# Regrouping the token products and reordering the engines' work in the first six chunks of a three-stage float32 kernel

## What was changed

The four token units of the head move from chunks 2, 3, 4 and 5 to chunks 4 and 5, two each, by the same table as in the other chunks: one stands before the key-value product, the other behind the transpose of x. TensorE transposes the keys before it makes the scores. ScalarE makes the high part of the transposed x before the sines, and splits token weights at the end of its chunk. VectorE makes the low part of the transposed x before it multiplies by cosine and sine. GpSimd makes `z_lo` of chunk c-1 in chunk c, behind the scaling of keys and queries, where it made that of chunk c-2 ahead of them. The split of the channel weights moves from chunk 6 to chunk 4, and parts 7 to 11 of the token weights are split one or two chunks earlier. Chunks from 6 on are otherwise as they were.

```diff
--- before.py
+++ after.py
@@ -44,12 +44,11 @@
 
 
 
-FIRST_UNITS = (None, None, (0, 0), (0, 1), (0, 2), (0, 3))
 UNITS = (((0, 4), (0, 5)), ((1, 0), (1, 1)), ((1, 2), (1, 3)), ((1, 4), (1, 5)), ((2, 0), (2, 1)), ((2, 2), (2, 3)))
 
 TILE_OF_SLOT = ((-1, 1, 2), (0, 0, 0), (0, 0, 1), (0, 0, 2), (0, 1, 0), (0, 1, 1))
 
-SPLITS = ((0, 1), (2, 3), (4,), (5,), (), (6,), (7,), (8, 9), (10, 11)) + ((),) * (BATCH * CHUNKS)
+SPLITS = ((0, 1), (2, 3), (4,), (5,), (), (6, 7), (8, 9), (10, 11)) + ((),) * (BATCH * CHUNKS)
 PASSES = ((0, 0), (0, 1), (1, 0))
 TOKEN_HALVES = (slice(0, 64), slice(64, P))
 
@@ -432,16 +431,18 @@
 
             pe.wait_ge(const_made, 4)
             for c in range(CHUNKS):
+                ya, yb = units(-1, c)
+                turn_k(c)
                 scores(c)
-                turn_k(c)
                 if c == 1:
                     pe.wait_ge(theta_lo, 1)
                 if c:
                     angles(c - 1, 0)
+                token_mix(ya)
                 keys_values(c)
                 attend(c)
-                token_mix(FIRST_UNITS[c])
                 transpose_x(c)
+                token_mix(yb)
             angles(CHUNKS - 1, 0)
             for b in range(BATCH - 1):
                 for c in range(CHUNKS):
@@ -629,14 +630,17 @@
                 if c:
                     whole_turns(c - 1)
                 copy_x(c)
+                xT_high(c)
+                if c:
+                    sines(c - 1)
+                keep_xT(c)
+                if c:
+                    z_high(c - 1)
+                if c == CHUNKS - 2:
+                    act.wait_ge(ch_in, 16)
+                    act.activation(WC[0][:], raw_ch[:], ACT.Copy).then_inc(ch_hi, 1)
                 for i in SPLITS[c]:
                     tok_high(i)
-                if c:
-                    sines(c - 1)
-                xT_high(c)
-                if c:
-                    z_high(c - 1)
-                keep_xT(c)
 
             for b in range(BATCH - 1):
                 for c in range(CHUNKS):
@@ -652,9 +656,6 @@
                     copy_x(g)
                     xT_high(g)
                     keep_xT(g)
-                    if g == CHUNKS:
-                        act.wait_ge(ch_in, 16)
-                        act.activation(WC[0][:], raw_ch[:], ACT.Copy).then_inc(ch_hi, 1)
                     for i in SPLITS[g]:
                         tok_high(i)
 
@@ -825,9 +826,9 @@
                     reduce_angle(c - 1)
                 decay_queries(c + 1)
                 update_state(c)
+                xT_low(c)
                 if c:
                     multiply_z(c - 1)
-                xT_low(c)
             for b in range(BATCH - 1):
                 for c in range(CHUNKS):
                     g = (b + 1) * CHUNKS + c
@@ -967,13 +968,15 @@
             pool.wait_ge(theta_hi, 1)
             pool.tensor_tensor(WT[1][:], raw_theta[:], f(WT[0][:]), ALU.subtract).then_inc(theta_lo, 1)
             for c in range(CHUNKS):
-                if c > 1:
-                    z_low(c - 2)
                 scale_keys(c + 1)
                 scale_queries(c + 1)
+                if c:
+                    z_low(c - 1)
+                if c == CHUNKS - 2:
+                    pool.wait_ge(ch_hi, 1)
+                    pool.tensor_tensor(WC[1][:], raw_ch[:], f(WC[0][:]), ALU.subtract).then_inc(ch_lo, 1)
                 for i in SPLITS[c]:
                     tok_low(i)
-            z_low(CHUNKS - 2)
             for b in range(BATCH - 1):
                 for c in range(CHUNKS):
                     g = (b + 1) * CHUNKS + c
@@ -985,9 +988,6 @@
                     if g + 1 < ALL:
                         scale_keys(g + 1)
                         scale_queries(g + 1)
-                    if g == CHUNKS:
-                        pool.wait_ge(ch_hi, 1)
-                        pool.tensor_tensor(WC[1][:], raw_ch[:], f(WC[0][:]), ALU.subtract).then_inc(ch_lo, 1)
                     for i in SPLITS[g]:
                         tok_low(i)
             z_low(ALL - 1)
```

## The computation

```python
# stage 1: recurrent attention with a decay for each key column
for t in range(S):
    state = alpha[:, :, t, :, None] * state + np.einsum('bhd,bhe->bhde', k[:, :, t], v[:, :, t])
    y[:, :, t] = np.einsum('bhd,bhde->bhe', q[:, :, t], state)
x = y.transpose(0, 2, 1, 3).reshape(B, S, H * D)
# stage 2: rotation by learned angles, mixing over tokens, mixing over channels
theta = x @ w_theta
zr, zi = x * np.cos(theta), x * np.sin(theta)
u = x + np.einsum('ts,bsd->btd', w_tok_r, zr) + np.einsum('ts,bsd->btd', w_tok_i, zi)
x = u + np.maximum(u @ w_ch, 0.0)
# stage 3: gated unit with a spatial mix
h = np.maximum(x @ w_in, 0.0)
u, v = h[..., :512], h[..., 512:]
v_n = (v - mean(v)) / np.sqrt(var(v) + 1e-06)
out = (u * (np.einsum('ts,bsd->btd', w_spatial, v_n) + b_spatial[None, :, None])) @ w_out
```

## Where the time went without the edit

| quantity | value |
|---|---|
| median of 3 runs | 617.98 us |
| profiled execution, its own time | 617.66 us |
| its span | 615.9 us |
| PE busy | 584.6 us (95%) |
| PEld busy | 554.0 us (90%) |
| DVE busy | 362.0 us (59%) |
| ACT busy | 223.8 us (36%) |
| POOL busy | 258.3 us (42%) |
| granted TensorE clock, mean | 0.994 |

### Profiler output for the unedited kernel

The page is one execution under the profiler, slowest core; times in us unless marked ns, Lnnn a source line. Parts: engine busy times, 40 slices in busy tenths (PEclk is TensorE's granted clock), DMA queues, the critical chain, the costliest instruction groups (busy, mean ns, idle before and its releaser), DMA issues.

```text
span 615.9 us, 11166 instructions
## 1 busy us (share of the span) xinstructions
PE 584.6 (95%) x4608; PEld 554.0 (90%) x4608; DVE 362.0 (59%) x565; ACT 223.8 (36%) x410; POOL 258.3 (42%) x205
## 2 busy tenths in 40 slices
PE   3798889999999999999987999999999999999998
PEld 3687879999999999999987978998999899989997
DVE  4889777685777876768733247737233723372132
ACT  2655554443443433434432125513131323142210
POOL 6755596653353544533513027336113621362130
PEclk9899999999999999999999999999999999999999
DMA  8733112152221321412033081200220020002002
GB/s 316 268 130 122 65 65 70 61 168 66 95 74 65 103 88 43 168 65 89 15 107 112 26 293 68 77 1 2 77 78 2 0 78 1 0 1 78 0 2 78
DMA packets 20259, 49.54 MB, mean 80 GB/s; under 512 B 1648, under 2 KB 15216, under 8 KB 19696
## 3 DMA queue, kind: packets, MB, share of 16 engines
q1 hardware_dynamic: 20208, 48.81, 23.2%
HBM read 39.37 MB, written 9.44 MB: 79 GB/s over the span
## 4 chain that ended last, share of the span: by engine, by line
PE 82%; DVE 7%; POOL 5%; ACT 3%; issue 3%; DMA 1%; SPq 0%; DVEq 0%; POOLq 0%; ACTq 0%
PE psY L410 20%; PE psF L507 8%; PE psS L507 8%; PE psC L429 7%; PE psC L392 5%; PE psS L485 5%; PE psF L475 5%; PE psF L485 3%; PE psS L343 3%; PE psS L495 3%; PE psF L495 3%; PE psF L371 3%; PE psS L475 3%; PE psF L376 2%; PE psF L355 2%
## 5 line engine op out<-in xcount | busy, mean ns | idle before, releaser
L947 POOL TENSOR_TENSOR z_lo<-cos_sin,z_hi 128x768 fp32r<-128x768 f32 x24 | 45.1, 1880 | 114.4 <-ACT z_hi L597 114.4
L1012 POOL TENSOR_TENSOR gated_lo<-u_gated,gated_hi 128x384 fp32r<-128x384 f32 x32 | 32.4, 1012 | 125.4 <-ACT gated_hi L697 125.3
L410 PE MATMUL psY<-tok_r_hi,z_hi 128*128 128x384 f32 x144 | 52.3, 363 | 6.6 <-POOL z_lo L947 3.8
L746 DVE TENSOR_TENSOR_SCAN akq<-akq,rtotal 128x516 f32<-128x516 f32 x24 | 52.0, 2167 | 0.7
L930 POOL TENSOR_TENSOR akq<-akq,after 128x512 f32<-128x512 f32 x24 | 45.1, 1880 | 7.7 <-DVE after L737 5.8
L410 PE MATMUL psY<-tok_i_lo,z_hi 128*128 128x384 f32 x144 | 48.3, 335 | 0.0
L410 PE MATMUL psY<-tok_i_hi,z_lo 128*128 128x384 f32 x144 | 48.3, 335 | 0.0
L410 PE MATMUL psY<-tok_r_hi,z_lo 128*128 128x384 f32 x144 | 48.2, 335 | 0.0
L410 PE MATMUL psY<-tok_i_hi,z_hi 128*128 128x384 f32 x144 | 48.2, 335 | 0.0
L410 PE MATMUL psY<-tok_r_lo,z_hi 128*128 128x384 f32 x144 | 48.1, 334 | 0.0
L697 ACT ACTIVATE gated_hi<-u_gated 128x384 fp32r<-128x384 f32 x32 | 16.8, 525 | 81.0 <-DVE u_gated L885 81.0
(11 more groups left out here) (141 smaller groups left out, 1721.7 us busy)
## 6 DMA issues: line engine op xcount, KB each, us to landing
akq<-akq SPq DMA_DIRECT2D x23, 770.0 KB, 4.5
v<-v_in SPq DMA_DIRECT2D x24, 192.0 KB, 4.7
x_dram<-u_f SPq DMA_DIRECT2D x8, 576.0 KB, 3.8
x_raw<-x_dram SPq DMA_DIRECT2D x4, 1152.0 KB, 5.8
out<-ot SPq DMA_DIRECT2D x24, 192.0 KB, 1.9
raw_tok_r<-w_tok_rT SPq DMA_DIRECT2D x6, 384.0 KB, 7.5
raw_tok_i<-w_tok_iT SPq DMA_DIRECT2D x6, 384.0 KB, 8.2
raw_sp<-w_spT SPq DMA_DIRECT2D x1, 2304.0 KB, 9.0
```

The lines of the kernel that those rows point to most:

```text
L410: mm = pe.matmul(psY[:, j, 0:HALF], Z[s][l][:, q, tile(j)], W[m][:, s, half(h)], start=(s == 0 and q == 0 and n == 0), stop=(s == CHUNKS - ...
L746: dve.tensor_tensor_scan(ALPHA[s], ALPHA[s], rtotal[:, 1:], rtotal[:, 0:1], ALU.mult, ALU.add).then_inc(decayed, 1)
L947: pool.tensor_tensor(Z[c][1][:], trigs[g % 2][:], f(Z[c][0][:]), ALU.subtract).then_inc(z_lo, 1)
```

## Timing with the edit

New time over old: 1.0135, so slower.

The kernel after takes 626.43 us (median of 4 runs, 625.32 to 627.73), the kernel before 617.89 us beside it: a ratio of 1.0135, with a 95% interval of 1.011 to 1.016, or 8.3 us more on 618. The profiled execution took 626.28 us with a span of 624.6 us, 8.7 us longer than that of before, and a mean granted clock of 0.986 where it was 0.994.

What follows compares the result with a forecast made beforehand. VectorE was taken to bound chunks 1 to 3, TensorE everything from chunk 4. Winning 1.7 us early and giving back 0.5 left 1.2 us less, 616.8 us; the stated prediction was 616.9 us, between 614.3 and 620.8.

Steps and rivals of the forecast that it cites:

- only the head matters: Whole kernel: from about 87 us on TensorE's work stays the same, 13.93 us a chunk; before, chunk 7's first unit starts at 86.81.
- VectorE sets the pace in chunks 1 to 3: Chunks 1 to 3 of the head: TensorE has little to do; VectorE waits 1.93 us for the turns of chunk 1.
- the scores of chunk 4 end 1.7 us earlier: Start of chunk 4: the earlier low part of the transposed x brings the scores' end, formerly 49.3 us, forward by 1.7 us.
- eat some: Early head: weight splits at ScalarE's chunk end, and `z_lo` and splits on GpSimd, take back an unsized part of the gain.
- chunks 4 to 6 take 38.0 us: Chunks 4 to 6: TensorE limits, 12.15 us each plus 1.56 us of angles in chunk 5; 38.0 us against 37.5 before.
- gave back 0.5 us: Chunks 4 to 6: units formerly hidden in chunks 2 and 3 are hidden no more, costing 0.5 us of the 1.7 won.
- The way to the other side that I named, the clock: Chunk 4: a dip to 0.50 after TensorE idles doubles about 4 us of work, giving 620.8 us; slower had chance 0.27.

## Afterwards

### Why the prediction was wrong

The prediction was 616.9 us, between 614.3 and 620.8, most likely no change; the kernel became 8.3 us slower, by a ratio of 1.0135 (1.011 to 1.016).

**That only the head matters, and that the start of the first unit of chunk 7 gives the time: right.** It moved from 86.81 to 95.47 us, by 8.66 us, and the span grew by 8.7.

**That VectorE sets the pace in chunks 1 to 3 and the new orders make the scores of chunk 4 end 1.7 us earlier: this step failed.** They end 5.2 us later, at 54.48 us against 49.3. The sum had VectorE's list as the limit and its waits getting shorter. The waits grew instead: from the mask of chunk 1 to that of chunk 6 VectorE is busy for 48.3 us in both kernels, in a stretch of 55.6 us before and 63.6 us after. Three things were not in the sum:

- *The transposes of the keys stand ahead of the scores and wait for the state.* I named that order nowhere in the sum. It puts the state's update into a ring, a chain of waits that closes from chunk to chunk, with scores, angles, turns and query scan; in the head VectorE waited 11.2 us for the scores (4.4 before), TensorE 9.4 us for the state (none before).
- *GpSimd's operations draw out VectorE's.* I took VectorE's work of a chunk as fixed, and the weight splits as something that would "eat some" of the gain. But the query scan takes 1.28 us beside an idle GpSimd and 2.20 us beside its scaling of the keys, the decay scan 1.22 and, in the kernels of the experiments, up to 2.82 us, the clamp of the angles 0.36 and up to 1.67 us. The kernel before has this too: its mean decay scan was 1404 ns where the shortest was 1.22 us, and its product with cosine and sine took 2.27 to 2.43 us in chunks 1 to 3 against 0.96 alone. In the kernel after the sum is the same and only the places differ, now the clamp and the query scan, on which the next scores hang. With TensorE's list as before and the other engines' orders as after, VectorE is busy 5.8 us longer in the head (54.1 us against 48.3): there this is the cost. The Trainium skill, "GPSIMD Engine Reference", section "Key points", says that GpSimd shares its SBUF interfaces with VectorE, with contention where VectorE's instruction is in a two-port mode or has two SBUF inputs. The traces agree: the scans, with two inputs in SBUF, are drawn out, while the operation that reads one operand from PSUM stays at 0.55 us. The clamp, with one tensor as input, is drawn out too; the sentence covers it only in a two-port mode, and no run here shows in which mode it ran.
- *The place of the weight splits.* When their high parts come at the end of ScalarE's chunk, GpSimd idles (2.55 us in one chunk) while it could do them, and then has `z_lo`, the split and the scaling of the keys back to back across the start of the next chunk.

**That chunks 4 to 6 take 38.0 us as TensorE's own work: too low by 3.0 us.** From the end of the scores of chunk 4 to the first unit of chunk 7 it was 95.47 - 54.48 = 41.0 us. The angles of chunk 4's start took 2.85 us at a reduced clock and not 1.56, which is 1.3 us; the second unit of chunk 6 waited 1.0 us for `z_lo`; the copies of x in chunks 4 and 5, 0.5 us each, stand on the chain too, since no channel mix covers them there. The prediction gave back 0.5 us for the token units that were hidden in chunks 2 and 3 and are not any more, which was too little: with them spread out again the kernel took 624.37 us, 2.4 us less by the ratios, with intervals that just touch.

**The way to the other side that I named, the clock, came true, but more often than I priced it.** I had one dip reach chunk 4 for 3.9 us. Three stretches of the head fall to a granted clock of 0.50, and each follows idle time of TensorE: it was busy for 0.28 us from 26 to 28 us, for none from 38 to 40 and for 0.24 us from 50 to 52. Behind the second the next 4 us were at 0.50, with the scores at 2.01 us and the angles at 3.02. The mean granted clock from 8 to 70 us is 0.89, and 0.94 before: (0.94 - 0.89) x 62 us = 3.1 us by these rows, an estimate. To this come the scores and angles of chunk 1, which also took 2.01 and 3.09 us although their window shows a granted clock of 1.00; before, they took 1.16 and 1.59. The row is no guide there: the scores of chunk 0 took 2.1 us in both kernels under 1.00 as well. And the slow chunk 1 need not be the change's doing: in the kernel before with only the splits of chunks 4 and later moved, where nothing differs up to chunk 3, the scores of chunk 1 took 2.08 us too, and the mask of chunk 4 came 1.5 us late. The Trainium skill, "TensorE: Matmul & The Clock Gate", section "What's actually happening", says that the throttled clock is the default and that activity releases it; the order of idle time and low clock in these rows agrees. No run changed the clock alone, so its share is not separated from that of the waits that bring it about. But with both changes on TensorE undone the row from 8 to 70 us says 0.97, above the 0.94 of before, and 5.4 us of the loss stayed (that run has a dip of its own later, 0.83 from 68 to 78 us).

**The main cause of the measured outcome.** The larger part, 5.4 of 8.3 us, comes with the new orders on ScalarE, VectorE and GpSimd: with both changes on TensorE undone the kernel took 623.66 us and was still that much slower than before (ratio 1.0087, 1.0063 to 1.0112, which is 3.9 to 6.9 us). TensorE's two changes on top of them add the other 2.9 us. What they would cost together on the kernel before was not run, so the split holds for this order of undoing. Among the new orders the moves of the weight splits cost most when tried singly, but that they do so in the kernel after is not shown. Made alone on the kernel before, the weight splits at the end of ScalarE's chunk cost 5.9 us (1.0095), their move into earlier chunks 3.8 us (1.0062), the transposed x ahead 2.6 us (1.0042), keys ahead of scores 2.0 us (1.0032), and GpSimd's new order of `z_lo` 0.7 us (1.0012), which is not clear of zero. In the first of these TensorE's token units also waited 6.1 us for `z_lo`, which they do for only 1.0 us in the kernel after. The first idea, that the keys ahead of the scores were to blame for most, fell: undone, it gave 1 us.

**What stays open.** The parts do not add up: the five single costs alone sum to 15.0 us, without the units, for a change of 8.3. They seem to replace one another: the scores of a chunk wait both for the state's ring and for GpSimd's scaling of the queries, and shortening one leaves the other. That is read from the traces of two kernels, not tested by freeing both chains. With the splits in their old place in a chunk, but still in the earlier chunks, the kernel after was only 2.0 us faster (1.0102, intervals overlap), with the ring and the low clock still in its trace. That the splits' two moves together would give back the 5.4 us was not run, nor the token units packed alone on the kernel before. The starts read from one execution each also carry up to 1.5 us that no edit explains: two kernels whose lists are the same up to chunk 3 start the mask of chunk 1 at 18.19 and 18.96 us, with TensorE at a different speed there, and the mask of chunk 4 at 51.08 and 52.56 us.

### What to carry to other kernels

Where several engines pass a chunk round, an operation belongs in the gap in which its engine waits anyway: with the weight splits moved out of GpSimd's wait for `z_hi` and behind it, the kernel before took 5.9 us more. Even in the gap they were not free, VectorE's product beside them took 2.3 us and not 1.0. Before an order is changed, follow for each list what the moved item waits for and who stands behind it, then look whether a ring closes, and read how long VectorE's operations last beside a busy and beside an idle GpSimd. Before calling a slower operation the cause, compare the engine's whole busy time in the stretch: here it was 48.3 us in both kernels. And when TensorE is not the limit, its idle gaps still have a price, because the work behind them may run at half the clock.

### What the runs showed of the hardware

- VectorE's scan of two SBUF operands and GpSimd's elementwise operations hardly overlap. The 128x516 scan took 1.22 or 1.28 us alone and up to 2.8 us beside GpSimd. With the scan from 43.02 to 45.84 us, GpSimd's `z_lo` and weight split, 1.8 us each alone, ran from 42.92 to 47.47: 4.55 us for the three, where the sum of the three alone is 4.8.
- A VectorE operation on one SBUF tensor and constants, 128x384, took 0.36 us alone and 1.47 or 1.67 us when it began during a weight split or a `z_lo` on GpSimd; it ended 0.2 us after GpSimd's operation in both cases.
- A granted clock of 0.50 came after TensorE had done nothing for 2 us, and the 9 angle matmuls then took 3.02 us, where they take 1.56 at full clock.
